# Experts' last slots: activations turned ahead of the register loads, and the slot table read directly

## The chip, the cores and the metric

One Trainium2 chip; the kernel runs on 1 of its 8 cores. The metric is the device time of the program in microseconds (us), lower is better. Each core has five engines that run their own instruction streams and meet at semaphores: TensorE (PE, with PEld for its weight loads), VectorE (DVE), ScalarE (ACT), GpSimd (POOL) and SyncE (SP). An engine's sequencer reads its instructions, does register work and branches itself, and hands the others on; the profile shows it as PEldq, DVEq, ACTq, POOLq.

## The reference

Three stages follow each other: causal attention with a decay bias (4 x 8 heads, 576 tokens, head size 64), a gated feed-forward layer with mixing along the sequence, and a mixture of experts. The change lies in the last one:

```python
def _moe2_ref(x, w_gate, w_local, w1, w2):
    B, S, D = x.shape                      # 4, 576, 512; 8 experts, F = 1024
    logits = np.einsum('bsd,de->bse', x, w_gate)
    local_gate = 1.0 / (1.0 + np.exp(-np.einsum('bsd,de->bse', x, w_local).squeeze(-1)))
    for b in range(B):
        prev_e = -1
        for s in range(S):
            fresh_e = int(np.argmax(logits[b, s]))
            if s == 0 or local_gate[b, s] < 0.5:
                e = fresh_e
            else:
                e = prev_e if prev_e >= 0 else fresh_e
            prev_e = e
            ...                            # p = softmax(logits[b, s])
            h = np.maximum(x[b, s] @ w1[e], 0.0)
            out[b, s] = p[e] * (h @ w2[e])
    return out
```

Each of the 2304 tokens goes through one expert of 8, which the data choose.

## The kernel before, in words

The program is written by hand, one block per engine and stage; nothing schedules it, so each engine does its work in the order of the code, and semaphores join the engines.

*Routing* ends with a table `slots` (128 x 25 x 2): the tokens are sorted by expert into tiles of 128 rows, called slots. There are `NSLOT` = 25 of them, 2304/128 = 18 (`SURE`) that are used whatever the data are, and up to 7 more because each expert's last tile may be part full. Column 0 of a slot is the token's number (2304, out of bounds, for a row without a token), column 1 its weight p. A row `steer` in memory holds for each slot its expert and the places of its weights in two rings, which the engines load into registers (`steering`, L1560): three loads a slot on PE (`tile_weights`).

*A used slot t* is a pipeline over the engines. GpSimd gathers the tokens' rows (`gather`). PE turns them (`turn_x`, L1730: 4 transposes); ScalarE rounds them to the high part, VectorE takes the low part. `up(t)` (L1745 to L1747) multiplies with w1: 2 halves of 512 columns x 4 pieces of the depth x 3 products (high-high, low-high, high-low) = 24 matmuls. ScalarE and VectorE apply the ReLU to one half each. `turn_h(t)` (L1770: 8 transposes, four into `tbank`, four into `obank`) turns the hidden values, and `down(t)` multiplies them with w2: 24 matmuls more. VectorE scales the result by the weight (`y`, L1706) and GpSimd writes y's rows to their tokens (`scatter`, L1541); rows without a token are out of bounds and dropped. The token numbers and weights that scatter and y use are copied first from `slots` into a two-buffer tile `sid` (`name_slots`, L1679), which must wait until the scatter of two slots before has landed (`scattered[u]`).

PE's order around slot t is `turn_h(t)`, `up(t+1)`, `turn_x(t+2)`, `down(t)`. It has three pieces: a loop over the 18 sure slots, two a round (`steps`, L1834), where three register loads stand ahead of the even slot's `turn_h` and the others between products (`load_next`); a loop over slots 18 to 21 (L1836), through `step`; and slots 22, 23 and 24, written out, also through `step`. `step` branches on whether slot t is used (L1594). If so it runs `used`, which loads six registers first; if not, `empty`, in which each engine only passes on the semaphores of the slot (`signal_after`: wait, one instruction of its own at L399, signal at L1583), so that counts agree. VectorE's empty arm also ran `name_slots`. GpSimd scatters all 25 slots, the empty ones too, and waits for all of them at the end.

Of the kernel before, what the change touches and what calls it, by code (L numbers as in the profile page):

```python
# [17 lines left out]
def moe_block(nc, q, k, v, s, w_in, g_ln, w_sg, b_sg, w_out, w_gate, w_local, w1, w2, out):  # L18
# [36 lines left out]
    with stack:  # L55
# [1429 lines left out]
        def _(sp):  # L1485
# [29 lines left out]
                load(e)  # L1515
            relay(E - 1)

        @block.gpsimd
        def _(pool):
            pool.wait_ge(x2_stored, 16 * (FROM + 2 * B))  # L1520
            pool.wait_ge(zero_stored, 16)
            pool.wait_ge(routed, marks["slots_done"])

            def gather(t, u):

                if not isinstance(t, int) or t >= 2:
                    pool.wait_ge(x_turned, t - 1)
                    stand_alone(pool)
                src = slots[:, bass.ds(t, 1), 0:1].rearrange("p a b -> p (a b)").bitcast(I32)
                nc.gpsimd.tensor_copy(gid[u][:, :], src).then_inc(gid_done, 1)  # L1530
                pool.wait_ge(gid_done, t + 1)
                stand_alone(pool)
                nc.gpsimd.indirect_dma_start(
                    out=xs[u][:, :], out_offset=None, in_=x2_dram,
                    in_offset=bass.IndirectOffsetOnAxis(ap=gid[u][:, :], axis=0)).then_inc(gathered[u], 16)

            def scatter(t, u):

                pool.wait_ge(y_out, FROM + t + 1)
                stand_alone(pool)  # L1540
                nc.gpsimd.indirect_dma_start(  # L1541
                    out=out_rows, out_offset=bass.IndirectOffsetOnAxis(ap=sid[u][:, 0:1].bitcast(I32), axis=0),
                    in_=y[u][:, :], in_offset=None, bounds_check=TOK - 1, oob_is_err=False).then_inc(scattered[u], 16)

            gather(0, 0)
            gather(1, 1)
            gather(2, 0)
            with pool.Fori(0, (NSLOT - 3) // 2) as g:
                for j in range(2):
                    gather(2 * g + 3 + j, 1 - j)  # L1550
                    scatter(2 * g + j, j)
            scatter(NSLOT - 3, 0)
            scatter(NSLOT - 2, 1)
            scatter(NSLOT - 1, 0)
            pool.wait_ge(scattered[0], 16 * ((NSLOT + 1) // 2))
            pool.wait_ge(scattered[1], 16 * (NSLOT // 2))

        def steering(eng, n, t):

            return eng.value_load(steer[0:1, bass.ds(n * NSLOT + t, 1)], min_val=0,  # L1560
                                  max_val=(E - 1, LOWS - 1, HIGHS - 1, E - 2, LOWS - 1)[n])
# [100 lines left out]
        @block.vector  # L1662
        def _(dve):
            def relu(t):
                dve.wait_ge(mm1_done, 2 * t + 2)
                nc.vector.tensor_scalar(hid[:, 512:FE], sbank[:, 1, :], 0.0, None, ALU.max).then_inc(hid_dve, 1)

            def x_low(t):
                dve.wait_ge(xsT_high, t + 1)
                nc.vector.tensor_sub(xsT_l[:, :, :], tbank[:, 0, :].rearrange("p (k n) -> p k n", k=KT),  # L1670
                                     xsT_h[:, :, :].bitcast(F32)).then_inc(xsT_low, 1)

            def step(t, u, one, two, uses, sure):
                def name_slots():

                    if not isinstance(uses, int) or uses:
                        dve.wait_ge(scattered[u], 16 * uses)
                    src = slots[:, bass.ds(t, 1), :].rearrange("p a b -> p (a b)")
                    nc.vector.tensor_copy(sid[u][:, :].bitcast(I32), src.bitcast(I32)).then_inc(sid_done, 1)  # L1679
                    dve.wait_ge(sid_done, t + 1)  # L1680

                def empty():
                    signal_after(dve, y_out, FROM + t)
                    signal_after(dve, hidT_high, 2 * t + 2, hidT_low, 2)
                    if one:
                        signal_after(dve, mm1_done, 2 * t + 4, hid_dve, 1)
                    if two:
                        signal_after(dve, xsT_high, t + 3, xsT_low, 1)
                    name_slots()
                    signal_after(dve, mm2_done, FROM + t + 1, y_out, 1)  # L1690

                def body(target):
                    for half, src in enumerate((tbank[:, 1, :], obank[:, 0, :])):
                        dve.wait_ge(hidT_high, 2 * t + half + 1)
                        rows = slice(half * FT // 2, (half + 1) * FT // 2)
                        nc.vector.tensor_sub(hidT_l[:, rows, :], src.rearrange("p (k n) -> p k n", n=P),
                                             hidT_h[:, rows, :].bitcast(F32)).then_inc(hidT_low, 1)
                    low_parts(dve, target, "w1")
                    if one:
                        relu(t + 1)  # L1700
                    if two:
                        x_low(t + 2)
                    low_parts(dve, target, "w2")
                    name_slots()
                    dve.wait_ge(mm2_done, FROM + t + 1)
                    nc.vector.tensor_scalar(y[u][:, :], sbank[:, 2, :], sid[u][:, 1:2], None, ALU.mult).then_inc(y_out, 1)  # L1706
                where_used(dve, t, total, sure, lambda: with_split(dve, t, body), empty)

            dve.sem_inc(y_out, FROM)
            x_low(0)  # L1710
            low_parts(dve, (0, 0, 1), "w2")
            relu(0)
            x_low(1)
            total = tiles_in_use(dve)
            step(0, 0, True, True, 0, True)
            step(1, 1, True, True, 0, True)
            for first, end, sure in ((1, SURE // 2, True), (SURE // 2, (NSLOT - 3) // 2, False)):
                with dve.Fori(first, end) as g:
                    step(2 * g, 0, True, True, g, sure)
                    step(2 * g + 1, 1, True, True, g, sure)  # L1720
            step(NSLOT - 3, 0, True, True, (NSLOT - 3) // 2, False)
            step(NSLOT - 2, 1, True, False, (NSLOT - 3) // 2, False)
            step(NSLOT - 1, 0, False, False, (NSLOT - 1) // 2, False)

        @block.tensor
        def _(pe):
# [6 lines left out]
            def tile_weights(t):  # L1733

                return [steering(pe, n, t) for n in range(3)]
# [13 lines left out]
            def up(t, weights, meanwhile=()):  # L1749

                e, low_place, high_place = weights
                pe.wait_ge(xsT_low, t + 1)
                pe.wait_ge(wlow_done, PIECES * e + PIECES // 2)
                for n in range(2):
                    for kk in range(KT):
                        cols = slice(kk * FE + 512 * n, kk * FE + 512 * (n + 1))
                        wh, wl = (ring[:, bass.ds(place, 1), cols].rearrange("p a n -> p (a n)")
                                  for ring, place in ((w_high, high_place), (w_low, low_place)))
                        mm = products(sbank[:, n, :], kk == 0, xsT_h[:, kk, :], xsT_l[:, kk, :], wh, wl, kk == KT - 1)
                        if n == 0:  # L1760
                            load_next(meanwhile)
                    mm.then_inc(mm1_done, 1)
# [39 lines left out]

            def step(t, u, one, two, uses):
                def used():
                    here = tile_weights(t)
                    if one:
                        next_up = tile_weights(t + 1)
                    turn_h(t)
                    if one:
                        up(t + 1, next_up)  # L1810
                    if two:
                        turn_x(u, uses)
                    down(t, here)

                def empty():
                    signal_after(pe, mm2_done, FROM + t)
                    signal_after(pe, hid_act, t + 1)
                    signal_after(pe, hid_dve, t + 1, h_turned, 2)
                    if one:
                        signal_after(pe, xsT_low, t + 2, mm1_done, 2)  # L1820
                    if two:
                        signal_after(pe, gathered[u], 16 * uses, x_turned, 1)
                    signal_after(pe, y_out, FROM + t)
                    signal_after(pe, hidT_low, 2 * t + 2, mm2_done, 1)

                where_used(pe, t, total, False, used, empty)
# [40 lines left out]
```

## Time and profile before

| what | value |
|---|---|
| time, median of 3 runs | 812.16 us (811.87 to 814.43) |
| span of the profiled execution, first to last instruction | 810.0 us (no other time stands beside it) |
| median less that span | 2.16 us |
| PE busy, share of the span | 754.3 us, 93% |
| VectorE, ScalarE, GpSimd busy | 57%, 43%, 25% |
| PE's granted clock, mean | 0.981 of full speed |
| expert stage | from about 500 us to the end |

A matmul's row lasts longer than its share, since matmuls are pipelined; the chain of waits gives what each adds. "issue" in it is time in which the engine waited for nothing that the profile shows, such as its sequencer's own work. Rows of a sequencer give a count, the shortest, median and longest duration in ns, and the first and last start.

### The profile page before, as it was taken

What the parts mean: (1) busy time and instruction counts of PE and PEld (TensorE: products, weight loads), DVE (VectorE), ACT (ScalarE), POOL (GpSimd) and SP (SyncE); (2) the same over time, 40 slices, a digit from 0 to 9 for tenths busy, and PEclk for the clock granted to TensorE, in tenths of its full rate; (3) what the DMA queues carried; (4) which work ended last, traced back from release to release, by engine and by line L of the source; (5) the groups of instructions that cost most, each with busy time, mean ns of one, the idle gap of its engine ahead of it and who ended that gap; (6) DMA issues with size and microseconds to landing.
All of it is one profiled execution on the core that took longest, in us unless ns stands there. A gap on an engine that the chain in (4) does not pass through costs nothing.

```text
span 810.0 us, 15674 instructions
## 1 busy us (share of the span) xinstructions
PE 754.3 (93%) x5035; PEld 651.3 (80%) x5036; DVE 460.7 (57%) x1021; ACT 346.2 (43%) x750; POOL 200.0 (25%) x374
## 2 busy tenths in 40 slices
PE   4699999999799999999999987899999999999992
PEld 2589888888588998987988967688888888887772
DVE  7689999888526435425523547647364564554221
ACT  2477877787433044035134123344334434251110
POOL 4268888654400000000000002111212212212121
PEclk9999999999999999999999999899999999999997
DMA  6724323441000001001001039616345454301010
GB/s 161 231 64 93 89 67 77 93 91 35 17 0 1 2 1 59 0 0 58 0 0 58 2 130 357 246 46 238 108 174 173 166 193 167 120 28 53 18 52 12
DMA packets 80927, 70.45 MB, mean 87 GB/s; under 512 B 61353, under 2 KB 61353, under 8 KB 80843
## 3 DMA queue, kind: packets, MB, share of 16 engines
q1 hardware_dynamic: 76874, 58.52, 23.3%
q0 software_dynamic: 4000, 11.28, 4.1%
q8 instruction: 28, 0.46, 0.2%
q14 instruction: 25, 0.20, 0.1%
HBM read 59.72 MB, written 11.90 MB: 88 GB/s over the span
## 4 chain that ended last, share of the span: by engine, by line
PE 90%; DVE 4%; issue 2%; DMA 1%; ACT 1%; SPq 1%; POOL 0%; POOLq 0%; ACTq 0%; DVEq 0%
PE sbank L1143 28%; PE sbank L1745 11%; PE sbank L1747 10%; PE sbank L1746 10%; PE tbank L780 6%; PE sbank L809 4%; PE sbank L810 3%; PE obank L853 3%; PE obank L780 3%; PE obank L859 2%; PE obank L1191 2%; PE tbank L1730 1%; PE tbank L1770 1%; PE obank L1770 1%; PE obank L864 1%
## 5 line engine op out<-in xcount | busy, mean ns | idle before, releaser
L1541 POOL DMA_INDIRECT out_dram<-y,sid x25 | 25.3, 1011 | 217.0 <-DVE y L1706 213.9
L1530 POOL COPY gid<-slots 128x1 int32 (+1 forms) x25 | 7.3, 293 | 287.9 <-DVE slots L1420 278.0
L1745 PE MATMUL sbank<-w_high,xsT_h 128*128 x184 | 74.8, 406 | 1.9 <-DVE xsT_l L1670 1.7
L1245 DVE TENSOR_TENSOR w_low<-w_low,w_high (+1 forms) x64 | 74.0, 1219 | 0.4 <-ACT w_high L1610 0.4
L1746 PE MATMUL sbank<-w_high,xsT_l 128*128 x184 | 72.5, 394 | 0.0
L1747 PE MATMUL sbank<-w_low,xsT_h 128*128 x184 | 72.4, 394 | 0.0
L584 ACT ACTIVATE probs<-sbank,nmax 128x128 f32<-128x128 f32 (+3 forms) x128 | 67.4, 534 | 11.0 <-DVE nmax L687 10.8
L1745 PE MATMUL sbank<-w_high,hidT_h 128*128 x176 | 70.8, 402 | 0.2
L809 PE MATMUL sbank<-k,q 128*128 128x256 f32 (+1 forms) x192 | 68.7, 370 | 0.9 <-ACT probs L584 0.9
L1610 ACT CAST w_high<-w_low (+1 forms) x64 | 62.3, 1051 | 16.6 <-SPq L1499 16.6
L1747 PE MATMUL sbank<-w_low,hidT_h 128*128 x176 | 68.8, 391 | 0.0
L1746 PE MATMUL sbank<-w_high,hidT_l 128*128 x176 | 68.7, 390 | 0.0
L687 DVE CUSTOM_DVE_ANT_0 sbank<-sbank,mask_wide 128x128 f32<-128x128 f32 (+3 forms) x128 | 60.5, 512 | 9.7 <-PE sbank L810 8.7
L810 PE MATMUL sbank<-k,q 128*128 128x256 f32 (+1 forms) x192 | 59.2, 320 | 0.0
L780 PE MATMUL tbank<-ident,probs 128*128 128x128 f32 x400 | 58.5, 278 | 0.5 <-DVE pT L704 0.3
L1706 DVE TENSOR_SCALAR y<-sbank,sid 128x512 f32<-128x512 f32 x22 | 16.5, 751 | 63.6 <-PE sbank L1747 62.8
L501 POOL CAST q<-q_both 64x576 fp32r<-64x576 f32 x64 | 41.8, 667 | 44.0 <-ACT q_both L573 41.4
L1633 ACT CAST hidT_h<-tbank 128x512 fp32r<-128x512 f32 x22 | 12.9, 586 | 92.4 <-PE tbank L1770 92.4
L780 PEld LDWEIGHTS tbank<-ident,probs 128*128 128x128 f32 x400 | 46.4, 142 | 6.1 <-issue 2.8
L1143 PE MATMUL sbank<-wsg_h,vn_h 128*128 128x288 f32 x160 | 48.2, 301 | 2.5 <-DVE vn_l L1077 1.9
L1143 PE MATMUL sbank<-wsg_l,vn_h 128*128 128x288 f32 x160 | 47.8, 299 | 0.0
L1143 PE MATMUL sbank<-wsg_h,vn_l 128*128 128x288 f32 x160 | 47.8, 299 | 0.0
(253 smaller groups left out, 1948.1 us busy)
## 6 DMA issues: line engine op xcount, KB each, us to landing
w_low<-in_moe_w_dram SPq DMA_DIRECT2D x16, 2048.0 KB, 13.8
k_raw<-in_k_dram SPq DMA_DIRECT2D x32, 128.0 KB, 2.5
q_raw<-in_q_dram SPq DMA_DIRECT2D x32, 128.0 KB, 2.5
v_raw<-in_v_dram SPq DMA_DIRECT2D x32, 128.0 KB, 2.3
x_dram<-x SPq DMA_DIRECT2D x4, 1024.0 KB, 4.4
win_raw<-in_moe_w_in_dram SPq DMA_DIRECT2D x1, 2048.0 KB, 8.9
wsg_raw<-in_moe_w_sg_dram SPq DMA_DIRECT2D x1, 1152.0 KB, 5.9
wout_raw<-in_moe_w_out_dram SPq DMA_DIRECT2D x1, 1024.0 KB, 11.3
```

Of the source, the lines that this page charges most:

```text
L501: return nc.gpsimd.tensor_copy(dst[OWN[u], Q_ALL[u]], q_flat[OWN[u], BOTH_ALL[u]].bitcast(F32))
L584: nc.scalar.activation(probs[u][:, OFF_P[i]:OFF_P[i] + W_P[i]], sbank[:, i, 0:W_P[i]], ACT.Exp, bias=nmax[:, n:n + 1], scale=-1.0, accum_o ...
L687: return nc.vector.tensor_tensor_reduce(scores, scores, mask, -1.0, LARGEST, ALU.add, ALU.min, least)
L780: return nc.tensor.transpose(dst, src, ident[:, :])
L809: nc.tensor.matmul(dst, q1[c][:, q_cols], k1[c][:, k_cols], start=first, stop=False)
L810: return nc.tensor.matmul(dst, q2[c][:, q_cols], k2[c][:, k_cols], start=False, stop=last)
L1143: mm = nc.tensor.matmul(dst, a[:, i, lhs_cols], b[:, i, rhs_cols], start=(n == 0), stop=(n == 3 * len(pairs) - 1))
L1245: nc.vector.tensor_sub(w, w.bitcast(F32), piece(w_high, high_place, i).bitcast(F32)).then_inc(wlow_done, 1)
L1610: nc.scalar.copy(piece(w_high, high_place, i), piece(w_low, low_place, i).bitcast(F32)).then_inc(whigh_done, 1)
L1745: nc.tensor.matmul(dst, xh, wh, start=first, stop=False)
L1746: nc.tensor.matmul(dst, xl, wh, start=False, stop=False)
L1747: return nc.tensor.matmul(dst, xh, wl, start=False, stop=last)
```

## The change

In `step`, PE's `turn_h(t)` now comes ahead of all register loads. The three loads of slot t+1 (`tile_weights(t + 1)`) come between `turn_h(t)` and `up(t + 1)`; the three of slot t, which only `down(t)` needs, go between the products of `up(t + 1)`, one behind each of the first three groups. For the last three slots (22, 23, 24), GpSimd's scatter and VectorE's y read token numbers and weights from `slots` itself; VectorE's used arm keeps the wait for the earlier scatter but drops the copy, and its empty arm drops both.

```diff
+        def named_by_slots(t):
+
+            return isinstance(t, int) and t >= NSLOT - 3
...
             def scatter(t, u):
 
+                name = slots[:, t, 0:1] if named_by_slots(t) else sid[u][:, 0:1]
                 pool.wait_ge(y_out, FROM + t + 1)
                 stand_alone(pool)
                 nc.gpsimd.indirect_dma_start(
-                    out=out_rows, out_offset=bass.IndirectOffsetOnAxis(ap=sid[u][:, 0:1].bitcast(I32), axis=0),
+                    out=out_rows, out_offset=bass.IndirectOffsetOnAxis(ap=name.bitcast(I32), axis=0),
...
                     if not isinstance(uses, int) or uses:
                         dve.wait_ge(scattered[u], 16 * uses)
+                    if named_by_slots(t):
+                        return
                     src = slots[:, bass.ds(t, 1), :].rearrange("p a b -> p (a b)")
...
-                    name_slots()
+                    if not named_by_slots(t):
+                        name_slots()
                     signal_after(dve, mm2_done, FROM + t + 1, y_out, 1)
...
-                    nc.vector.tensor_scalar(y[u][:, :], sbank[:, 2, :], sid[u][:, 1:2], None, ALU.mult).then_inc(y_out, 1)
+                    weight_of = slots[:, t, 1:2] if named_by_slots(t) else sid[u][:, 1:2]
+                    nc.vector.tensor_scalar(y[u][:, :], sbank[:, 2, :], weight_of, None, ALU.mult).then_inc(y_out, 1)
...
             def step(t, u, one, two, uses):
                 def used():
-                    here = tile_weights(t)
-                    if one:
-                        next_up = tile_weights(t + 1)
+                    here = []
                     turn_h(t)
                     if one:
-                        up(t + 1, next_up)
+                        up(t + 1, tile_weights(t + 1),
+                           (lambda n=n: here.append(steering(pe, n, t)) for n in range(3)))
+                    else:
+                        here = tile_weights(t)
                     if two:
                         turn_x(u, uses)
                     down(t, here)
```

How it stands on the engines. PE at the head of slot 18's used arm, before (TENSOR_LOAD is a register load, `hid` the hidden values, ISA register work):

```order
L1594 COMPARE_AND_BRANCH
L1560 ISA
L1560 TENSOR_LOAD steer
...
L1560 TENSOR_LOAD steer
L1560 ISA x2
L1770 MATMUL tbank<-ident,hid 128x128 [waits hid_dve,hid_act]
L1770 MATMUL tbank<-ident,hid 128x128 x3
L1770 MATMUL obank<-ident,hid 128x128 x4
L1752 REGISTER_ALU
L1753 ISA [waits xsT_low]
```

Six loads stood between the branch and the transposes, and none between these and `up`. PE at the same place in the changed kernel (an odd slot of the same loop):

```order
L1599 COMPARE_AND_BRANCH
L1774 REGISTER_ALU
L1779 MATMUL tbank<-ident,hid 128x128 [waits hid_dve,hid_act]
L1779 MATMUL tbank<-ident,hid 128x128 x3
L1779 MATMUL obank<-ident,hid 128x128 x4
L1565 ISA
L1565 TENSOR_LOAD steer
...
L1756 MATMUL sbank<-w_low,xsT_h 128x512
L1565 ISA
L1565 TENSOR_LOAD steer
L1565 ISA x2
```

The transposes follow the branch, three loads follow them, and the other three follow a product group each. VectorE at the end of the program, slot 24, before: the y of a used slot, then the empty arm:

```order
L1679 COPY sid<-slots 128x2 [waits scattered0]
L1706 TENSOR_SCALAR y<-sbank,sid 128x512 [waits mm2_done,sid_done]
L1572 UNCONDITIONAL_BRANCH
L1679 COPY sid<-slots 128x2 [waits y_out,hidT_high,scattered0]
L1596 UNCONDITIONAL_BRANCH [waits sid_done,mm2_done]
```

and in the changed kernel:

```order
L1715 TENSOR_SCALAR y<-sbank,slots 128x512 [waits mm2_done,scattered0]
L1577 UNCONDITIONAL_BRANCH
L1601 UNCONDITIONAL_BRANCH [waits y_out,hidT_high,mm2_done]
```

The empty arm (the last two rows before, the last row now) lost the copy and its waits for a scatter and for itself.

## Rows read from the trace of the kernel before

**Rows 1.** The page: chain by engine; costliest groups (busy, mean ns | idle, releaser).

```profile
PE 90%; DVE 4%; issue 2%; DMA 1%; ACT 1%; SPq 1%; POOL 0%; POOLq 0%; ACTq 0%; DVEq 0%
...
L1706 DVE TENSOR_SCALAR y<-sbank,sid 128x512 f32<-128x512 f32 x22 | 16.5, 751 | 63.6 <-PE sbank L1747 62.8
```

**Rows 2.** The chain in order of time, slots 16 to 21: start, duration, what.

```profile
716.61 0.44 PE tbank L1770 x4
...
728.63 0.23 PE sbank L1747
728.86 0.44 PE tbank L1770 x4
...
741.17 1.42 issue
742.59 0.63 PE tbank L1770 x4
...
749.14 0.44 PE tbank L1730 x4
...
755.05 0.88 issue
...
768.39 1.30 issue
...
782.15 0.90 issue
```

**Rows 3.** PE's sequencer at the head of slot 18, by line: branch, loads, behind transposes.

```profile
L1594 PEldq COMPARE_BRANCH  x1: 83/83/83, 737.8 to 737.8; - x1
...
L1560 PEldq TENSOR_LOAD <-steer x6: 297/300/309, 738.0 to 741.8; - x6
...
L1752 PEldq ALU_OP  x1: 36/36/36, 742.6 to 742.6; - x1
```

**Rows 4.** PE's sequencer by line in slot 16, then in slots 18 and 19.

```profile
L1752 PEldq ALU_OP  x2: 32/34/36, 715.2 to 726.7; - x2
...
L1745 PEldq FUSED_REGOPS  x1: 46/46/46, 715.4 to 715.4; - x1
...
L1745 PEldq FUSED_REGOPS  x1: 46/46/46, 716.4 to 716.4; - x1
...
L1775 PEldq FUSED_REGOPS  x2: 37/40/42, 745.8 to 759.2; - x2
...
L1594 PEldq COMPARE_BRANCH  x2: 73/121/169, 750.8 to 751.1; - x2
```

**Rows 5.** Timeline of PE's weight loads in slot 0's `up`, [idle before <-releaser].

```profile
518.96 0.19 PEld L1745 LDWEIGHTS sbank<-w_high,xsT_h 128*128 128x128 f32 x1 [0.32 <-issue]
...
521.98 0.19 PEld L1745 LDWEIGHTS sbank<-w_high,xsT_h 128*128 128x128 f32 x1 [0.50 <-issue]
```

**Rows 6.** Timeline of the end: last y, last four scatters, slot 23's copy.

```profile
795.56 0.75 DVE L1706 TENSOR_SCALAR y<-sbank,sid 128x512 f32<-128x512 f32 x1 [4.10 <-PE sbank L1747]
797.23 1.01 POOL L1541 DMA_INDIRECT out_dram<-y,sid  x1 [10.34 <-DVE y L1706]
...
798.57 1.01 POOL L1541 DMA_INDIRECT out_dram<-y,sid  x1 [0.33 <-issue]
799.90 0.17 DVE L1679 COPY sid<-slots 128x2 int32<-128x2 int32 x1 [2.42 <-DMA out_dram<-y,sid]
801.13 0.99 POOL L1541 DMA_INDIRECT out_dram<-y,sid  x1 [1.55 <-DVEq L1583]
...
803.31 0.98 POOL L1541 DMA_INDIRECT out_dram<-y,sid  x1 [1.19 <-DMA out_dram<-y,sid]
```

**Rows 7.** Sequencers at the end, by line: PE's signals (two stretches), GpSimd's drain.

```profile
L1583 PEldq EVENT_SEMAPHORE  x4: 51/51/51, 798.0 to 799.8; - x4
...
L1583 PEldq EVENT_SEMAPHORE  x2: 51/51/51, 798.8 to 799.8; - x2
...
L55 POOLq DRAIN  x1: 4152/4152/4152, 805.6 to 805.6; - x1
```

## The prediction

> **What bounds the kernel now.** I read the chain of work that ended last first. TensorE (PE) is 90% of it, and 2% is "issue", time in which the engine waited for nothing that the profile shows; the expert stage wrote y 22 times [rows 1], so of the 25 slots 22 are used: 18 in the first loop, slots 18 to 21 through `step`, and slots 22 to 24 are empty. In time order the chain is solid matmul up to slot 18. Slot 16's step opens with its transposes at 716.61, and slot 17's straight behind slot 16's last product (728.63 + 0.23 = 728.86), each group of four taking 0.44 us. Slots 18, 19, 20 and 21 open with 1.42, 0.88, 1.30 and 0.90 us of issue, and the first four transposes after each gap take 0.63 instead of 0.44 us [rows 2]. So each of the four slots pays its gap plus 0.19: 4.50 + 0.76 = **5.26 us** in all, on the path that sets the end.
>
 For slot 18 it passes the branch at 737.8, 3.4 us before the array runs dry at 741.17, does six register loads that start from 738.0 to 741.8, 0.75 us apart, and leaves the transposes only at 742.6 [rows 3]: 4.5 us of loading against 3.4 us of lead. Slots 19 and 21 have no loop branch, so their gaps are smaller.
>
> The second place is the end. Slot 21's y ends at 796.31 and its scatter starts at 797.23, 0.92 us later. Slot 22's scatter follows 1.34 us behind, but slot 23's table copy (sid) waits for slot 21's scatter to land and runs at 799.90, and the scatters of slots 23 and 24 start only at 801.13 and 803.31 [rows 6]. GpSimd's last drain, 4.15 us from 805.6, closes the program [rows 7]; it stands behind the last landing in both kernels.
>
> **The change, part by part.** (1) *Slots 18 to 21, transposes ahead of all loads.* At the head of the step nothing but the branch is left between `down` and `turn_h`; the sequencer arrives with 3.4 us (slot 18) to 4.2 us of lead (slot 19: branch at 750.8, array dry at 755.05 [rows 2, 4]) and needs some 0.4 us. The gap goes: gain 5.26. What is late next? Slot 17 answers: in the first loop every odd slot's `turn_h` comes right behind `down`, as it will here, and it lost nothing [rows 2], so the hidden values that it waits for, and behind it y and the gathers, were in time.
>
> (2) *The three loads of slot t+1, now between `turn_h` and `up`.* They cost 3 x 0.75 = 2.25 us of sequencer time, and 0.25 us from the last transpose to the first product (715.2 to some 715.45 in slot 16 [rows 4]). What covers them is what the array still has queued. The sequencer's lead isn't free to grow: when it had issued the four transposes of slot 20's x (745.8 [rows 4]), the array still had them and, up to their start at 749.14 [rows 2], 3.34 us of products ahead. At 0.227 us a product (0.23 rounded, rows 2) that is 14.7 products and 4 transposes, some 18.5 pairs of weight load and matmul; slot 19's 4.2 us of products give the same. So when the eighth transpose of `turn_h` is in, 18.5 - 8 = 10.5 products stand ahead: 10.5 x 0.227 + 0.87 = 3.25 us until `up` could start. Loads and entry take 2.5, so `up` starts in time with some 0.75 us of lead.
>
> (3) *The three loads of slot t, now one behind each of `up`'s first three products of three.* Slot 16 has just this: its product groups leave the sequencer at 715.4, 716.4 and on, 1.0 us apart [rows 4]; the array takes 3 x 0.227 = 0.68. Each load eats 0.32 us of lead: 0.75, 0.43, 0.11, then -0.21. So the fourth group would be some 0.2 us late, after which the sequencer runs ahead again. Slot 0, where the lead was nil, bounds it: groups at 518.96 to 521.98, 1.0 us apart, with PE's weight load idle up to 0.50 us before each [rows 5]. I add 0.1 us for a weight load no longer prefetched and take 0.3 us a slot, 4 x 0.3 = **1.2 us** back. Ends: nothing if the lead is 0.3 longer than I make it; 0.7 a slot (2.8 us) if it is 0.4 shorter. PE's net is 5.26 - 1.2 = **4.06 us**, ends 2.5 and 5.26.
>
> [...]
>
> (4) *The last slots' names.* `named_by_slots` holds for slots 22, 23 and 24 only, and these are empty here: their edit to the y product is never executed. What is executed is the empty arm without the wait for an earlier scatter, without the copy (0.17 us each) and without the wait for that copy. The three scatters then follow their signals alone. GpSimd takes one scatter each 1.34 us: slot 23 at 798.57 + 1.34 = 799.91, slot 24 at 801.25 at the earliest. Their signals come from PE's chain of empty slots: PE's last signal of slot 23 was out at 798.8 and had waited for no scatter, and its first of slot 24 came at 799.8, behind a branch [rows 7]. From there three hops (ScalarE, VectorE, PE) remain. Slot 23's PE signals, one more than slot 24's, span 798.0 to 798.8; I take 0.6 us and 0.15 to VectorE's y signal, 800.55, and the scatter at +0.92 = 801.5. Now: 803.31. Gain **1.8 us**; at most 2.06 (GpSimd's own pitch); at least 1.2, if slot 24 still needs 2.18 us behind slot 23 (801.13 to 803.31), as now. The scatter's index list comes from `slots` in place of `sid`: both are one word for each of 128 partitions. No row shows a scatter reading `slots`; the nearest, four scatters reading `sid`, take 0.98 to 1.01 us, and a copy of a column of `slots` is as ordinary, so I take no cost. Not more than half a scatter each, 3 x 0.5 = 1.5 us, enters the range.
>
> Nothing waits behind a new wait: the change adds none. GpSimd's gathers of slots 18 on stand ahead of the three scatters as before, SP's weight loads are done.
>
> **Sum** against the profiled execution: 810.0 - 4.06 - 1.8 = 804.1 us of span. The median of the runs stands 2.16 us over that span, so 806.3.
>
> **Rivals.**
> *No bubble.* If the sequencer's lead is deeper, edits 2 and 3 are free: 812.16 - 5.26 - 1.8 = 805.1. For it: in slot 16 the same six loads cost nothing [rows 2, 4]. Against: there three of them ran ahead of the transposes, with the full lead of 4.2 us.
> *The tail gives nothing.* Landings that overlap may be drawn out, so that the last one is no earlier: 812.16 - 4.06 = 808.1. For it: four scatters share a queue. Against: slot 22's started 1.34 us behind slot 21's, and nothing in the rows slowed.
> *The idle stays.* If the gap is the branch and not the loads, PE gains nothing and the tail alone counts: 812.16 - 1.8 = 810.4. Against: the loads fill the time from 738.0 to 742.6 without a break [rows 3].
> *Slower: the wait moves behind the transposes.* If the sequencer could only go on from `turn_h` when the array starts it, its lead would be 0.87 us; then `up` starts 2.5 - 0.87 = 1.63 us late, and each of three loads adds 0.32: 2.59 us a slot, 10.4 in all against 5.26. With the tail, 812.16 + 10.4 - 5.26 - 1.8 = 815.5. It turns slower where a slot's bubble passes (5.26 + 1.8) / 4 = 1.77 us. For it: slot 0 shows the loads uncovered [rows 5]. Against: in slot 16 the sequencer left the transposes at 715.2, 1.4 us before the array began them at 716.61 [rows 2, 4].
>
> **How the numbers follow.** Forecast 806.3: 0.60. No bubble 805.1: 0.17. Tail nothing 808.1: 0.10. Idle stays 810.4, or something near no change that I don't see: 0.08. Moved wait 815.5: 0.05. A measurement of this kernel can tell about 0.3% (2.4 us) from no change. Faster by more: 0.60 + 0.17 + 0.10 = 0.87; within 0.08; slower 0.05. The range takes the first three with their ends: down to 812.16 - 5.26 - 2.06 = 804.8 and 0.4 for the runs' own spread, up to 812.16 - 2.5 - 1.2 = 808.5 and 0.5 for slower scatters or spread: 804.4 to 809.0.
>
> **What would show it.** In the chain of the changed kernel the four issue rows ahead of the L1770 transposes are gone and these take 0.44 us; in `up` of slots 19 to 22 the fourth product group, the second load after the first at worst, has a short issue gap of 0.2 to 0.4 us on PE's weight loads; steps 18 to 21 last some 12.5 us each. In the tail the last scatter starts some 5.9 us after the last y starts, not 7.75. I am wrong if issue of over 1 us stands between transposes and `up`, or if slots 23 and 24 still scatter over 1.6 us apart.

## The result, and the profile after

| | before | after |
|---|---|---|
| time, median of 4 runs | 812.1 us (811.87 to 814.43) | 806.64 us (805.33 to 807.12) |
| span of the profiled execution | 810.0 us | 805.0 us |
| end of slot 17's products to the start of the last y (slots 18 to 21) | 741.17 to 795.56: 54.39 us | 740.99 to 792.47: 51.48 us |
| start of the last y to the end of the span | 14.44 us | 12.53 us |

The ratio is 0.9932, 95% interval 0.9915 to 0.995: faster, 5.5 us by the medians. The forecast was 806.3, range 804.4 to 809.0. Of the 5.0 us between the two spans, 2.91 lie in slots 18 to 21, 1.91 at the end, and 0.18 ahead of slot 18, where nothing was changed.

The chain of the changed kernel in order of time (start, duration, what), in answer to [rows 2]:

```profile
728.70 0.44 PE tbank L1779 x4
...
740.99 0.44 PE tbank L1779 x4
741.42 0.44 PE obank L1779 x4
...
753.97 0.44 PE tbank L1779 x4
...
766.76 0.44 PE tbank L1779 x4
...
779.61 0.44 PE tbank L1779 x4
...
792.47 0.76 DVE y L1715
```

The four issue rows ahead of the transposes are gone, and each group of four takes 0.44 us. The slots now last 12.98, 12.79, 12.85 and 12.86 us, where slot 17 lasts 12.29. What is left over stands inside `up`. The chain through slot 19's step:

```profile
754.40 0.44 PE obank L1779 x4
754.84 0.23 PE sbank L1754
755.07 0.23 PE sbank L1755
755.30 0.23 PE sbank L1756
755.53 0.23 PE sbank L1754
...
755.99 0.23 PE sbank L1756
756.21 0.41 PE sbank L1754
756.62 0.23 PE sbank L1755
756.86 0.23 PE sbank L1756
757.09 0.06 issue
757.15 0.49 PE sbank L1754
757.64 0.23 PE sbank L1755
757.87 0.23 PE sbank L1756
758.10 0.23 PE sbank L1754
```

L1754 is the first product of each group of three. In the third group it takes 0.41 us of the chain in place of 0.23, in the fourth 0.06 of issue and 0.49: 0.18 + 0.32 = 0.50 us lost. The sequencer's rows of the same step say why (first and last start at the end): the head of `turn_h` (L1774), the loads, and the moments at which it reached the four groups.

```profile
L1774 PEldq ALU_OP  x1: 36/36/36, 750.2 to 750.2; - x1
...
L1565 PEldq TENSOR_LOAD <-steer x6: 295/302/310, 751.7 to 756.4; - x6
...
L1754 PEldq FUSED_REGOPS  x1: 46/46/46, 754.0 to 754.0; - x1
...
L1754 PEldq FUSED_REGOPS  x1: 46/46/46, 755.0 to 755.0; - x1
...
L1754 PEldq FUSED_REGOPS  x1: 46/46/46, 756.0 to 756.0; - x1
...
L1754 PEldq FUSED_REGOPS  x1: 46/46/46, 757.1 to 757.1; - x1
```

The sequencer reached the transposes at 750.2 and the first load only at 751.7: it sat some 1.4 us on eight transposes. The products' starts in the timeline of that step count what the array had not begun. When the sequencer was at its wait for the hidden values (L1775, 750.3), that was 15 products and, with them, the eight transposes that it was to hand on next, 23 matmuls; when it came out behind the transposes (751.6), nine products and the eight transposes, 17. So counted it came to slots 18, 20 and 21 with 20, 21 and 23 and left each with 17. The first loop of the same kernel shows the same: to slots 1, 5 and 13 the sequencer came with 22, 24 and 24, took 1.1 to 1.5 us from the wait to its next row, and left with 17; to the other 15 slots it came with 17 or fewer, and took 0.12 to 0.17 us. And in all ten kernels none of the 720 rows a kernel that stand directly ahead of a product of this stage (L1754 and L1756 here) has more than 17 matmuls ahead of it that the array had not begun; 209 to 253 of them have just 17.

Two rows more say that it wasn't the hidden values that the sequencer waited for. The first is the changed kernel's: VectorE wrote the last of them from 748.1 to 748.8. The second is the kernel before, slot 18, where the array was dry: the sequencer passed its wait for them at 742.5 and was behind the eight transposes at 742.6 [rows 3].

```profile
L1671 DVE TENSOR_SCALAR hid<-sbank x1: 692/692/692, 748.1 to 748.1; 128x512 f32<-128x512 f32 x1
...
L1766 PEldq EVENT_SEMAPHORE  x1: 51/51/51, 742.5 to 742.5; - x1
```

Against the array's own times (754.84, 755.53, 756.21, 757.09) the groups came with leads of some 0.8, 0.5 and 0.2 us and none.

The end of the program, timeline (start, duration, idle before <- releaser), in answer to [rows 6]:

```profile
792.47 0.75 DVE L1715 TENSOR_SCALAR y<-sbank,sid 128x512 f32<-128x512 f32 x1 [4.09 <-PE sbank L1756]
...
794.14 1.01 POOL L1546 DMA_INDIRECT out_dram<-y,sid  x1 [9.79 <-DVE y L1715]
795.46 1.01 POOL L1546 DMA_INDIRECT out_dram<-y,slots  x1 [0.30 <-issue]
796.82 0.99 POOL L1546 DMA_INDIRECT out_dram<-y,slots  x1 [0.35 <-issue]
798.31 0.99 POOL L1546 DMA_INDIRECT out_dram<-y,slots  x1 [0.50 <-issue]
```

The last scatter starts 5.84 us behind the last y's start, where it was 7.75. No scatter waits for a landing, and reading `slots` costs nothing that shows: 0.99 and 1.01 us each, as before. The last scatter follows VectorE's last signal, which is out at 797.4:

```profile
L1588 DVEq EVENT_SEMAPHORE  x9: 21/21/21, 793.7 to 797.4; - x9
```

### The profile page after: what moved, and what is told of

It reads as the page before. It is cut to its first block, busy times and chain, and to the rows that moved or that the text cites. A ratio compares the mean times of both kernels' runs of the same rounds, so it can differ in the third digit from the quotient of the medians.

```text
span 805.0 us, 15675 instructions
## 1 busy us (share of the span) xinstructions
PE 756.1 (94%) x5035; PEld 651.2 (81%) x5036; DVE 460.2 (57%) x1018; ACT 346.2 (43%) x750; POOL 200.0 (25%) x374
## 4 chain that ended last, share of the span: by engine, by line
PE 88%; DVE 4%; SPq 3%; issue 1%; DMA 1%; ACT 1%; POOL 0%; POOLq 0%; ACTq 0%; DVEq 0%
PE sbank L1143 28%; PE sbank L1754 11%; PE sbank L1756 10%; PE sbank L1755 10%; PE tbank L780 5%; PE sbank L809 3%; PE sbank L810 3%; PE obank L853 3%; PE obank L780 3%; PE obank L1191 2%; PE obank L859 2%; PE tbank L1739 1%; SPq L407 1%; PE tbank L1779 1%; PE obank L1779 1%
## 5 line engine op out<-in xcount | busy, mean ns | idle before, releaser
L1754 PE MATMUL sbank<-w_high,xsT_h 128*128 x184 | 75.6, 411 | 2.2 <-DVE xsT_l L1675 1.7
L1546 POOL DMA_INDIRECT out_dram<-y,sid x22 | 22.3, 1014 | 211.1 <-DVE y L1715 211.1
L1756 PE MATMUL sbank<-w_low,xsT_h 128*128 x184 | 72.4, 394 | 0.0
L1754 PE MATMUL sbank<-w_high,hidT_h 128*128 x176 | 70.9, 403 | 0.2
L1756 PE MATMUL sbank<-w_low,hidT_h 128*128 x176 | 68.9, 391 | 0.0
```

The costliest lines, as they stand in the source:

```text
L1754: nc.tensor.matmul(dst, xh, wh, start=first, stop=False)
L1756: return nc.tensor.matmul(dst, xh, wl, start=False, stop=last)
```

## The experiments

The theory was the prediction's: the gaps were register loads that outran the sequencer's lead; what comes back in `up` is the same loads where the lead is short; the end was long because the empty slots waited for landings. Two stretches are compared throughout: slots 18 to 21, from the end of slot 17's products to the start of the last y, and from there to the end of the span.

**Each half alone.** The first kernel has only PE's new order:

```diff
-                    here = tile_weights(t)
-                    if one:
-                        next_up = tile_weights(t + 1)
+                    here = []
                     turn_h(t)
                     if one:
-                        up(t + 1, next_up)
+                        up(t + 1, tile_weights(t + 1),
+                           (lambda n=n: here.append(steering(pe, n, t)) for n in range(3)))
+                    else:
+                        here = tile_weights(t)
```

> Only PE's order is changed (transposes ahead of the loads, slot t's loads between the products); scatters and copies stay as before. If the two halves of the change are independent, the stretch from the end of slot 17's products to the start of the last y falls from 54.39 us to the changed kernel's 51.48 (gain 2.9), the stretch from the last y's start to the end stays at 14.4, and the time is about 812.1 - 2.9 = 809.2. Rival: the two halves share their gain (an earlier y meets an end that was waiting for something else), then the stretch at the end is off 14.4 by over 0.5 us.

Measured: 808.99 us, ratio 0.9963 (0.995 to 0.9976). Slots 18 to 21: 739.49 to 791.09, 51.60 us; the end 805.9 - 791.09 = 14.81. The stretch is the changed kernel's. The end is 0.4 longer than before, within the 0.5 set for it.

The second kernel has the other half: the changed kernel with the old order of `step`.

```diff
-                    here = []
+                    here = tile_weights(t)
+                    if one:
+                        next_up = tile_weights(t + 1)
                     turn_h(t)
...
-                        up(t + 1, tile_weights(t + 1),
-                           (lambda n=n: here.append(steering(pe, n, t)) for n in range(3)))
-                    else:
-                        here = tile_weights(t)
+                        up(t + 1, next_up)
```

> Only the last three slots' names and scatters are changed; PE's order is as before. Independent halves: the four issue gaps of 4.5 us in all stay, the stretch from the last y's start to the end falls from 14.44 to 12.53 us, and the time is about 812.1 - 1.9 = 810.2. Rival, a scatter that reads the slot table costs more of its own: scatters longer than 1.01 us each.

Measured: 809.75 us, ratio 0.9973 (0.9959 to 0.9986). Slots 18 to 21 take 741.96 to 796.33, 54.37 us, with the four gaps; the end takes 808.8 - 796.33 = 12.47. So the halves are independent: the product of the two ratios is 0.9936, and the whole change has 0.9932.

**The wait or the copy.** The changed kernel, but the empty arm of the last slots keeps the wait for the earlier scatter, still without the copy:

```diff
-                    if not named_by_slots(t):
-                        name_slots()
+                    name_slots()
```

> The changed kernel, but VectorE's empty arm of the last three slots keeps the wait for the earlier scatter to land; only the copy is gone. If the wait made the end long (mine), the last y's start to the end is 13.9 to 14.4 us, nearly as before the change: slot 23's scatter again starts some 2.5 us behind slot 22's. Rival, the copy and the wait for it made it long: it stays near 12.5 us.

Measured: the end takes 805.6 - 791.37 = 14.23 us (one run, 807.35 us). Its chain:

```profile
792.26 0.55 issue
...
793.04 2.64 DMA out_dram<-y,sid
...
795.99 0.73 issue
...
796.72 2.11 DMA out_dram<-y,slots
...
798.89 0.98 POOL out_dram L1546
```

The landings are back in the chain and slot 23's scatter starts 2.37 us behind slot 22's (794.35). Of the 1.91 us, 1.70 were the wait and some 0.2 the copy. One run could be off by as much, but its trace says the same: slot 24's scatter starts 1.02 us after VectorE's wait for slot 22's landing is over (797.87 to 798.89), and 1.23 us after it in the kernel before, where the copy stands between (802.08 to 803.31). The program's wait there is for slot 22's landing; the chain puts slot 23's in its place.

**Where the lost time in `up` comes from.** The changed kernel with slot t's three loads behind groups 5, 6 and 7 of `up(t + 1)` in place of 1, 2 and 3:

```diff
-            def up(t, weights, meanwhile=()):
+            def up(t, weights, meanwhile=(), half=0):
...
-                        if n == 0:
+                        if n == half:
                             load_next(meanwhile)
...
-                           (lambda n=n: here.append(steering(pe, n, t)) for n in range(3)))
+                           (lambda n=n: here.append(steering(pe, n, t)) for n in range(3)), 1)
```

> The changed kernel, but slot t's three loads stand behind the product groups 5 to 7 of up(t+1) in place of groups 1 to 3. If the sequencer's lead runs out in the first half (mine), it has grown to some 2.4 us by group 5 and the loads are hidden: the issue gaps on PE's weight loads in slots 18 to 21 are gone, slots last 12.3 us each in place of 12.8 to 13.0, the stretch of four slots is 49.2 us and the time some 2.3 us below the changed kernel's, about 804.3. Rival: the third and fourth groups wait for operands, not for the sequencer; then slots still last 12.8 us.

Measured: 804.61 us, ratio to the kernel before 0.991 (0.9896 to 0.9924). Slots 18 to 21: 741.22 to 790.27, 49.05 us. Its chain through the same groups, one slot earlier:

```profile
742.09 0.23 PE sbank L1754
...
742.79 0.23 PE sbank L1754
...
743.47 0.23 PE sbank L1754
...
744.15 0.23 PE sbank L1754
```

Four groups, 0.68 to 0.70 us apart, none late. So the operands were there and the sequencer was what the third and fourth groups waited for, and the changed kernel loses 51.48 - 49.05 = 2.43 us to it, 0.61 a slot.

Two kernels size that. One does each of slot t's loads twice:

```diff
-                           (lambda n=n: here.append(steering(pe, n, t)) for n in range(3)))
+                           (lambda n=n: here.append([steering(pe, n, t) for _ in range(2)][1]) for n in range(3)))
```

> The changed kernel, but each of slot t's three loads between the products is done twice. If the sequencer's lead is used up by the third group (mine), each of the three extra loads lies on the path at its full 0.75 us, and one group more loses 0.25 us for a weight load that isn't ahead: 4 x (2.25 + 0.25) = 10 us, the stretch of four slots 61.5 us in place of 51.48 and the time about 816. Rival, loads hidden behind products whatever their number, the lost time having another cause: the stretch stays near 51.5.

Measured: one run, 814.28 us, where the kernel before took 811.2 beside it (810.93 to 813.55). One run is thin, but the stretches say slower too: slots 18 to 21 take 740.59 to 800.04, 59.45 us, 5.06 more than before the change, and the end gives back only 1.9. The stretch is 7.97 more than the changed kernel's, or 0.66 for each of 12 extra loads. PE's weight loads of groups 2 to 4 of `up` in slot 19's step (timeline, idle before <- releaser):

```profile
757.36 0.19 PEld L1754 LDWEIGHTS sbank<-w_high,xsT_h 128*128 128x128 f32 x1 [0.66 <-issue]
759.03 0.19 PEld L1754 LDWEIGHTS sbank<-w_high,xsT_h 128*128 128x128 f32 x1 [1.15 <-issue]
760.72 0.19 PEld L1754 LDWEIGHTS sbank<-w_high,xsT_h 128*128 128x128 f32 x1 [1.16 <-issue]
```

The groups stand 1.68 us apart, so the second load adds 0.65 to 0.7, not the 0.75 that I put in. The sign and the place are the theory's, the size is 2 us under what I expected. About half of that is the price of a load, 12 x 0.09. The other half is the 0.25 us a slot that I had added for one more late group. It isn't on the path: before each late group the array waits for the sequencer anyway (its weight loads idle 0.66 to 1.16 us), and a first product that takes 0.49 us only makes that wait shorter.

The other spreads the same three loads behind groups 1, 3 and 5:

```diff
-                        if n == 0:
+                        if (n * KT + kk) % step_of == 0:
                             load_next(meanwhile)
...
-                           (lambda n=n: here.append(steering(pe, n, t)) for n in range(3)))
+                           (lambda n=n: here.append(steering(pe, n, t)) for n in range(3)), 2)
```

> The changed kernel, but slot t's three loads stand behind groups 1, 3 and 5 of up(t+1). By a lead of 0.75 us at the first group, 0.32 lost a load and 0.41 won back by a group without one, the lead never falls under 0.4 us. If a weight load needs about 0.3 us of lead to cost nothing, the stretch is 49.0 to 49.5 us, as with the loads in the second half. Rival, a lead under some 0.7 us costs already: groups 2 and 4 lose 0.2 each, and the stretch is 50.5 to 51.

Measured: one run, 804.25 us; 740.62 to 789.96, 49.34 us, 0.29 over the kernel that loads in the second half. Slot 18's step pays more than half of that (12.42 us against 12.25; its weight loads idle 0.19 and 0.22 us in two groups); slots 19 to 21 show no issue gap. In slot 20 the second group left the sequencer at 766.5 and was on the array at 766.90, in its usual 0.23 us: a lead of some 0.4 us was enough there. One of 0.2, as measured in the changed kernel's third group, wasn't (0.41 us for 0.23).

**What the end still holds.** With no scatter waiting, the end is three scatters of empty slots, 1.3 to 1.5 us apart, that write no row (80 packets each, all under 512 B). This kernel branches around them (registers loaded early, where GpSimd is idle) and around the waits for them:

```diff
+            def if_used(t, then):
+
+                with pool.If(total > t):
+                    then()
+                with pool.Else():
+                    stand_alone(pool)
...
-            scatter(NSLOT - 3, 0)
+            if_used(NSLOT - 3, lambda: scatter(NSLOT - 3, 0))
...
-            pool.wait_ge(scattered[0], 16 * ((NSLOT + 1) // 2))
-            pool.wait_ge(scattered[1], 16 * (NSLOT // 2))
+            for u in range(2):
+                pool.wait_ge(scattered[u], 16 * (NSLOT - 3) // 2)
+            for t in range(NSLOT - 3, NSLOT):
+                if_used(t, lambda: pool.wait_ge(scattered[t % 2], 16 * (t // 2 + 1)))
```

> The changed kernel, but GpSimd branches around the scatters of slots 22 to 24 where they are empty, and around the waits for them. If the end is the chain of scatters and landings (mine), the last y's start to the end falls from 12.5 to about 1.67 + 2.4 + 0.4 for branches + 4.6 for the drain and the last signals = 9.1 us, a gain of 3.4. Rival, the other engines' passage through the empty slots sets the end (it takes 5 us from the last y) or GpSimd's drain grows: the gain is under 2 us.

Measured: one run, 803.26 us; the end is 801.5 - 792.30 = 9.2 us. GpSimd's final drain starts at 797.4 in place of 800.6 and takes 3.91 us. The total came out closer than its parts: the branches behind the last landing took 0.8 us (796.6 to 797.4) and not 0.4, and the drain was 0.24 us shorter. VectorE was through the empty slots at 797.4 too; whether a GpSimd that came sooner would find the end set there, no run shows.

Last, both together, loads in the second half and no empty scatters:

> Loads of slot t in the second half of up(t+1) and the empty scatters skipped, together. Both gains add: stretch of four slots 49.1 us, end 9.1 us, time about 804.6 - 3.4 = 801.2. Rival: with the y earlier something else ends last, and the sum of the two falls short by over 1 us.

Measured: 800.93 us (799.48 to 801.99), ratio to the kernel before 0.9878 (0.9862 to 0.9894); slots 18 to 21 take 739.46 to 788.51, 49.05 us, and the end 797.8 - 788.51 = 9.29. The gains add, and the kernel beats both others. The end of its chain, and its drain:

```profile
788.51 0.76 DVE y L1726
...
789.40 0.55 issue
...
790.17 1.01 POOL out_dram L1546
```
```profile
L55 POOLq DRAIN  x1: 3909/3909/3909, 793.6 to 793.6; - x1
```

The last chain entry now is the last scatter that has tokens; behind it come its landing, the branches and the drain.

## Why the prediction was right, and where a term was off

*The gaps.* Right. The prediction took them for six loads against 3.4 to 4.2 us of lead, worth 5.26 us. With the loads out of the way altogether (second half) the stretch falls from 54.39 to 49.05, 5.34 us. With PE's order alone the gaps go, with the scatters alone they stay.

*The three loads ahead of `up`.* Right, and by the reasoning given. It put the sequencer 0.75 us ahead at `up`'s first product, from a lead of some 18.5 pairs of weight load and matmul, an estimate from the chain's times; measured were some 0.8 in each of the four slots. Counted by the products' starts in the timeline no row shows more than 17, and the 1.4 us that the sequencer sat on the transposes are the time in which 23 fell to 17. The rival of a deeper lead falls with it, since groups in `up` were late.

*The three loads between the products.* This is the term that was mis-sized. The step had leads of 0.75, 0.43, 0.11 and -0.21 us, counted only the fourth group as late, and allowed 0.1 us for a weight load that isn't ahead: 0.3 a slot, 1.2 in all. That 0.1 was an estimate that no run shows. The leads were about right (some 0.8, 0.5, 0.2, none), and so was the fourth group: in slot 19 it started 2.31 us behind the first, where 2.06 is the time without a delay (742.09 to 744.15 in the kernel that loads in the second half), so it was 0.25 late. What was too low is the price of its weight load: the first product took 0.49 us in place of 0.23, 0.26 and not 0.1. The two make 0.51 us, all of the 0.50 that the chain shows lost there. The third group's 0.18, which the prediction didn't have, isn't a loss of its own: the sequencer set when the fourth could start, and without the 0.18 the array would have waited that much longer for it. Slot 18 lost more, 0.73: its first load held the sequencer 0.15 us longer than the others, for a reason that the rows don't show, and its fourth group came 0.45 late. Measured 2.43 us in all, inside the bound of 2.8 but twice the value taken. PE's net gain so was 2.91 us instead of 4.06.

*The end.* Right: 1.91 us against 1.8, through the wait and not the copy. The last scatter was to start 5.2 us behind the last y's end and did at 5.09, and as foreseen behind the signals of the empty slots: VectorE's last was put at 4.24 us from y's end and came at 4.2. The cost allowed for a scatter that reads `slots`, up to 0.5 us each, isn't there.

*The sum.* 2.91 + 1.91 = 4.8 us of span against 5.9. The medians differ by 5.5. What the medians show beyond the spans, 0.5 us, is no larger than the spread of single runs (before: 811.87 to 814.43), and I ascribe it to nothing. So it is luck in part that the median came within 0.3 us of the forecast: PE's term was 1.15 too high, and the end (0.1), the 0.18 ahead of slot 18 and this 0.5 made up for most of it. Without them it would still have been inside the range.

*The slower rival* did not come, and its mechanism isn't there: in slot 19 the sequencer was at the first load at 751.7, 2.3 us before the array began the transposes at 753.97. Its threshold fits: the whole change was to turn slower where a slot loses over 1.77 us; with doubled loads a slot lost 2.6, and the one time was 814.28, 3.1 us over the kernel before.

## What to carry to other kernels

Register loads cost PE nothing here while its sequencer was ahead: 49.05 us for the four slots with slot t's three in the second half of `up`, 54.39 with all six at the head of the branch. So spread them over a stretch of long instructions, not at the head of a branch and not close behind short ones. Reckon that a product which comes late can pay twice: the fourth group in slot 19 paid 0.25 us for the delay and 0.26 for its weight load. Where several groups in a row were late, as with the doubled loads, they stood 1.68 us apart, the sequencer's pace, and the array still waited 0.23 to 0.73 us ahead of each: there only the last weight load counts. A slot that does nothing should wait for nothing and issue nothing: a wait that protects a buffer is wasted where the buffer isn't written (1.70 us here).

## What was not expected of the hardware

PE's sequencer was at most 17 matmuls ahead of the array at each of its rows directly ahead of a product of the expert stage, in all ten kernels, and the changed kernel's was 17 ahead behind the transposes of slots 18 to 21 too, with products (0.23 us each) and transposes (0.11 us) counted alike. Counted in time the lead so depended on what it was made of: 17 products were some 4.1 us (the median in the changed kernel, from the sequencer's row to the start of its product), nine products and eight transposes 3.04 us in each of slots 18 to 21. In the fourth group of slot 19, ahead of which PE's weight loads had been idle for 0.49 us (757.15), the first product took 0.49 us of the chain in place of 0.23. A second register load directly behind another added 0.66 us (doubled loads), where a load at the head of a step had taken 0.75 [rows 3]. GpSimd's last drain took 4.15 us in every kernel with four scatters behind the last y, and still 3.91 with one.

In the kernel with PE's order alone the end was 0.4 us longer than before, and the traces show where. Slot 24's scatter waits for slot 22's to land. Of the 80 small packets of slot 22's scatter (started 794.10), 75 went out between 795.7 and 795.9, and the last five only at 796.90 to 796.94, as a 16 KB packet of instruction fetch ended that had taken from 795.55 to 796.91. In the kernel before, that fetch took 0.93 us and not 1.36 (800.04 to 800.97), and the last five packets went out at 800.95 to 800.99. In all eight kernels that scatter slot 22 five packets leave as that fetch ends, the first of them within 0.02 us of its end. So a fetch that took 0.43 us longer fits the 0.4, and part of what the old waits cost may have been waiting for it. That the fetch holds the packets up is read from these times; no run moved it, so it stays open.
